# TensorE's order within a tile of a retention stage, and the reads of ranks and scaling of keys that go with it

## The chip, the core and the metric

One core of one Trainium2 chip runs the whole program. The metric is the device time of one execution in microseconds (us). The engines named below are TensorE (PE; its weight loads are listed apart as PEld), VectorE (DVE), ScalarE (ACT), GpSimd (POOL) and SyncE (SP), which here only starts DMAs. Each engine works through its own list of instructions in the order in which they were written, and waits only on semaphores.

## The reference

The computation is a retention layer (attention with a decay in place of a softmax), then a mixture of eight experts with one expert for each token, then a feed-forward network with a squared ReLU.

```python
scores = scale * np.matmul(q, k.transpose(0, 1, 3, 2))     # (8, 8, 576, 64)
Dmat = np.where(rel >= 0, gamma[:, None, None] ** rel[None, :, :], 0.0)
x = np.matmul(scores * Dmat[None, :, :, :], v)             # -> 4608 tokens x 512
logits = x @ w_gate + modality_bias[modality_id]           # 8 experts
e_idx = np.argmax(logits, axis=1)
out[mask] = gate_w[mask, None] * (np.maximum(x[mask] @ w1[e], 0.0) @ w2[e])
h = np.maximum(x @ w_in, 0.0)
return h * h @ w_out
```

## The kernel before

The program has three stages. The first goes over 36 tiles of 128 tokens (`TILES`), all eight heads of a tile at once; the second over tiles of tokens sorted by expert; the third over groups of 512 tokens. The change lies in the first stage alone, which ends near 256 us of the 1526.0.

Nine tiles (`PAIR`) hold two sequences of 576 tokens. I write t for the tile and n for its place among the nine. The tile with n = 4 is the seam, in which one sequence ends and the next begins. A tile with n = 0 has no earlier state to read, and a tile with n = 8 adds none.

What a tile needs from each engine, in the code's names:

- SP loads the tile's q, k and v (`load_tile`) into one of five buffers, and goes on when the outputs of the tile five before it are done. It also loads sixteen pieces of expert weights, one behind each of the loads of tiles 9 to 16 and of 18 to 25.
- POOL multiplies k by the decay (`scale_k`, into one of three buffers `k_s`) and scatters finished rows of x to the region of their expert in HBM (`scatter`, an indirect DMA that POOL itself prepares). For the first tiles it also clears padding rows.
- PE does `scores` (8 matmuls), `transpose_x` of the tile before, `transpose_q` and `transpose_k` of the next, `ranks` of the tile two before, `add_state`, `gate_logits` of the tile before, and `outputs`, whose first eight matmuls read the masked scores and whose last four read the state. The 8 and 4 matmuls of float32 show as 16 and 8 instructions in the trace; `ranks` is two matmuls in bfloat16.
- DVE applies the causal mask to the scores while it copies them out of PSUM (`mask_scores`, two instructions), multiplies the transposed q by its decay (`queries_t`), finds each token's row in its expert's region (`route_b`: the rank from PSUM plus a running `base`, then masked, summed and cast), and picks each token's expert (`route_a`, six short instructions that end in `onehot`). For tiles 18 to 25 and 27 to 34 it also computes the low half of a piece of weights.
- ACT copies the transposed k, the outputs (`xt_a`), the state and the rows of x out of PSUM, and computes the softmax's sum.

`ranks` writes the bank `ps_route`, and so does `gate_logits`, in other columns of it. So `gate_logits` waits until `route_b` of an earlier tile has read the ranks: the count `ROUTE_A + 3` in its wait is the third instruction of `route_b`, which updates `base`. No scheduler takes part: what stands in a loop's body is the order.

Of the kernel before, what the change touches and what calls it, by code (L numbers as in the profile page):

```python
# [9 lines left out]
ALU = mybir.AluOpType  # L10
# [4 lines left out]
P = 128  # L15
BATCH, HEADS, SEQ, HD = 8, 8, 576, 64
TOKENS, DIM = BATCH * SEQ, HEADS * HD
EXPERTS, FF, FF2 = 8, 1024, 2048
# [18 lines left out]
RING = 3  # L37
# [52 lines left out]
def routed_network(nc, q, k, v, modality, w_gate, mod_bias, w1, w2, w_in, w_out, decay, out):  # L90
# [26 lines left out]
    with ExitStack() as ctx:  # L117
# [346 lines left out]
        @block.gpsimd  # L464
        def _(pool):
            pool.memset(wg_sb[:], 0.0).then_inc(s_pool0, 1)
            pool.memset(ident[:], 0.0).then_inc(s_pool0, 1)
            pool.memset(ones[:], 1.0).then_inc(s_pool0, 1)
            pool.wait_ge(s_pool0, 3)
            pool.affine_select(out=ident[:], in_=ident[:], compare_op=ALU.not_equal, fill=1.0, base=0,  # L470
                               pattern=[[-1, P]], channel_multiplier=1).then_inc(s_pool0, 1)

            pool.affine_select(out=causal[:], in_=ones[:], compare_op=ALU.is_ge, fill=0.0, base=0,
                               pattern=[[1, P]], channel_multiplier=-1).then_inc(s_pool0, 1)
            pool.iota(iota_i[:], [[1, SLOTS]], base=0, channel_multiplier=0).then_inc(s_pool0, 1)
            pool.iota(token_i[:], [[P, TILES]], base=0, channel_multiplier=1).then_inc(s_pool0, 1)
            pool.iota(pad_rows[:, :, DIM:ROW].bitcast(I32), [[P, EXPERTS], [0, ROW - DIM]], base=TOKENS, channel_multiplier=1).then_inc(s_pool0, 1)

            def scatter(t):

                r = t % RING
                pool.wait_ge(x_ready, t + 1)
                pool.wait_ge(route_step, ROUTE * (t + 1))
                pool.sem_inc(scatters_begun, 1)
                pool.indirect_dma_start(x_sorted, bass.IndirectOffsetOnAxis(ap=place_i[:, r, :], axis=0),
                                        x_row[r][:], None).then_inc(scattered[r], 16)

            def scale_k(t):
                pool.wait_ge(k_loaded[t % IN_RING], loaded(t))
                if t == 0:  # L490
                    pool.wait_ge(decay_loaded, 16)
                if t >= RING:
                    pool.wait_ge(o_done, t - RING + 1)
                pool.tensor_tensor(
                    k_s[t % RING][:].rearrange("p (h d) -> p h d", h=HEADS),
                    qkv[t % IN_RING][:, 1, :].rearrange("p (h d) -> p h d", h=HEADS),
                    decay_sb[:, t % PAIR, 1, :].unsqueeze(2).broadcast_to([P, HEADS, HD]), ALU.mult).then_inc(k_scaled, 1)

            for t in range(TILES):
                scale_k(t)  # L500
                if t >= 3:
                    scatter(t - 3)
                if 0 < t <= EXPERTS:
                    pool.memset(pad_rows[:, t - 1, 0:DIM], 0.0).then_inc(pads_zeroed, 1)
            for t in range(TILES - 3, TILES):
                scatter(t)


            pool.wait_ge(table_step, TABLE_STEPS)
            count = pool.value_load(table[0:1, T_N:T_N + 1], min_val=SURE, max_val=SLOTS - 1)  # L510
            active = pool.value_load(table[0:1, T_A:T_A + 1], min_val=1, max_val=EXPERTS)

            def load_weights(a):

                e = pool.value_load(table[0:1, bass.ds(T_EID + a, 1)], min_val=0, max_val=EXPERTS - 1)
                pool.wait_ge(w1_h_ready, PIECES * a)
                pool.wait_ge(w1_l_ready, PIECES * a)
                pool.sem_inc(w_begun, 1)
                pool.dma_start(w1_raw, w1_v[e]).then_inc(w1_loaded, 16)
                pool.wait_ge(w2_h_ready, PIECES * a)  # L520
                pool.wait_ge(w2_l_ready, PIECES * a)
                pool.sem_inc(w_begun, 1)
                pool.dma_start(w2_raw, w2_v[e]).then_inc(w2_loaded, 16)

            def load_next_weights(done):
                with pool.If(active > done):
                    load_weights(done.with_bounds(min_val=1, max_val=EXPERTS - 1))

            pool.wait_ge(x_in_loaded[0], 32)
            with pool.If(active > 1):  # L530
                load_weights(1)

            def tile(t, u, i, more):
                pool.wait_ge(y_ready, t + 1)
                pool.sem_inc(y_begun, 1)
                pool.indirect_dma_start(y_rows, bass.IndirectOffsetOnAxis(ap=meta[:, u, 0:1].bitcast(I32), axis=0),  # L536
                                        y_sb[:, u, :], None).then_inc(y_stored[u], 16)

                nxt = pool.value_load(table[0:1, bass.ds(T_SWAP + t, 1)], min_val=0, max_val=EXPERTS - 1)
                with pool.If(nxt > 0):  # L540
                    load_next_weights(nxt + 1)

            expert_tiles(pool, count, tile)
# [180 lines left out]
        def _(dve):  # L724
# [64 lines left out]
            def route_a(t):  # L789
# [3 lines left out]
                if t > 0:  # L793
# [14 lines left out]
                dve.tensor_scalar(onehot[:, 0:EXPERTS], down8[:], chosen[:, 0:1], None, ALU.is_equal)\  # L808
                   .then_inc(route_step, 1)

            def route_b(t):

                r = t % RING
                s0 = ROUTE * t + ROUTE_A
                dve.wait_ge(rank_done, t + 1)
                dve.tensor_tensor(place8[:], ps_route[:, 0:EXPERTS], base[:], ALU.add).then_inc(route_step, 1)  # L816
                dve.wait_ge(route_step, s0 + 1)
                dve.tensor_tensor(place8m[:], place8[:], onehot[:, 0:EXPERTS], ALU.mult).then_inc(route_step, 1)  # L818
                dve.tensor_tensor(base[:], base[:], ps_route[:, P:P + EXPERTS], ALU.add).then_inc(route_step, 1)  # L819
                dve.wait_ge(route_step, s0 + 3)  # L820
                dve.reduce_sum(place_f[:], place8m[:], axis=AX.X).then_inc(route_step, 1)
                dve.wait_ge(route_step, s0 + 4)
                if t >= RING:

                    dve.wait_ge(scattered[r], 16 * (t // RING))
                dve.tensor_copy(place_i[:, r, :], place_f[:]).then_inc(route_step, 1)
                dve.tensor_copy(x_row[r][:, C_TOKEN:C_TOKEN + 1].bitcast(I32), token_i[:, t:t + 1]).then_inc(route_step, 1)

                dve.wait_ge(exp_done, t + 1)
                dve.tensor_scalar(total[:], sum_all[:, t:t + 1], 1e-9, None, ALU.add).then_inc(route_step, 1)  # L830
                dve.wait_ge(route_step, s0 + 7)
                dve.reciprocal(x_row[r][:, C_GATE:C_GATE + 1], total[:]).then_inc(route_step, 1)
# [19 lines left out]
                dve.tensor_tensor(w_l[:, i, :], w_raw[:, i, :], w_h[:, i, :], ALU.subtract).then_inc(first_l, 1)  # L852

            for t in range(TILES):
                mask_scores(t)
                if t == 0:
                    decay_columns(3)
                    decay_columns(4)
                    dve.wait_ge(decay_t_ready, SPREADS)
                if t + 1 < TILES:  # L860
                    queries_t(t + 1)
                if t >= 2:
                    route_b(t - 2)
                if t == 1:
                    set_bias()
                if t // PAIR >= PAIRS - 2 and t % PAIR < KF:
                    first_piece_low(t % PAIR + (t // PAIR - (PAIRS - 2)) * KF)
                if t > 0:
                    route_a(t - 1)
                if t == SEAM:  # L870
                    first_in_line(t - 1)
            dve.wait_ge(route_step, ROUTE * (TILES - 2) + ROUTE_A)
            dve.tensor_copy(early[:], base[:]).then_inc(early_known, 1)
            route_b(TILES - 2)
            route_a(TILES - 1)
            route_b(TILES - 1)

            def x_t_low(t):
# [190 lines left out]
        def _(pe):  # L1069
# [62 lines left out]
            def gate_logits(t):  # L1132
                pe.wait_ge(xt_ready, t + 1)
                if t == 0:
                    pe.wait_ge(s_setup_dma, 48)
                    pe.wait_ge(bias_step, 2)
                else:
                    pe.wait_ge(route_step, ROUTE * (t - 1) + ROUTE_A + 3)
                for m in range(KD):
                    ins = mm(ps_route[:, 2 * P:3 * P], xt_a[:, m, :], wg_sb[:, m, :], start=(m == 0), stop=(m == KD - 1))  # L1140
                ins.then_inc(logits_done, 1)
# [42 lines left out]
            transpose_k(0)  # L1184
            for t in range(TILES):
                scores(t)
                if t == 0:
                    transpose_decay(3)
                    transpose_decay(4)
# [6 lines left out]
                if t + 1 < TILES:  # L1196
                    transpose_q(t + 1)
                    transpose_k(t + 1)
                if t >= 2:
                    ranks(t - 2)  # L1200
                if t % PAIR < PAIR - 1:
                    add_state(t)
                if t > 0:
                    gate_logits(t - 1)
                outputs(t)

            transpose_x(TILES - 1)
# [178 lines left out]
```

## Time and profile before

| | us |
|---|---|
| median of 3 runs | 1527.28 |
| lowest and highest of them | 1527.09 and 1528.81 |
| the profiled execution's own time | 1527.57 |
| its span | 1526.0 |
| PE busy in the span | 1493.1 (98%) |
| PE weight loads busy | 1247.9 (82%) |
| DVE busy | 614.5 (40%) |
| ACT busy | 433.7 (28%) |
| POOL busy | 120.8 (8%) |

Busy times are sums over the whole span. They say which engine is busiest on average, but not what sets the pace of one stage: for that, the starts of the groups of one tile are read in the timeline. The span is the time between the first and last instruction that the profiler saw; the execution's own time is 1.57 us longer.

### The profile page before, as it was taken

How to read it: one execution, taken by the hardware profiler on the slowest of the kernel's cores; microseconds unless marked ns; L12 is line 12 of the kernel's file. 1: busy time of each engine (PE TensorE's matmuls, PEld its weight loads, DVE VectorE, ACT ScalarE, POOL GpSimd, SP SyncE). 2: the span in 40 equal slices, each digit the busy share in tenths (PEclk: the TensorE clock that was granted, in tenths of full speed). 3: DMA queues.
4: the chain of work that ended last, by engine and by line, in shares of the span. 5: the costliest groups of instructions: out<-in, count | busy, mean ns of one | idle time of the engine just before them, and what ended most of it. 6: DMA issues, size and time to landing. Idle time of an engine off the chain costs nothing.

```text
span 1526.0 us, 24960 instructions
## 1 busy us (share of the span) xinstructions
PE 1493.1 (98%) x8553; PEld 1247.9 (82%) x8554; DVE 614.5 (40%) x1308; ACT 433.7 (28%) x805; POOL 120.8 (8%) x134
## 2 busy tenths in 40 slices
PE   8999998999999999998999999999999999999999
PEld 7888886788888888887888888888888888888887
DVE  6888897442224422222543232322323232232322
ACT  4344443321112211121432232222223222222322
POOL 3323321010000000000000000000000000000000
PEclk9999999999999999999999999999999999999999
DMA  9788662641111111112311010010101001010000
GB/s 194 186 201 197 159 140 110 211 152 48 42 42 42 42 42 48 42 51 75 125 42 56 0 55 0 19 36 0 55 0 55 0 18 37 0 55 0 27 0 27
DMA packets 151289, 100.33 MB, mean 66 GB/s; under 512 B 117084, under 2 KB 125440, under 8 KB 151232
## 3 DMA queue, kind: packets, MB, share of 16 engines
q1 hardware_dynamic: 142416, 71.77, 18.1%
q0 software_dynamic: 7952, 27.68, 4.9%
q8 instruction: 34, 0.56, 0.2%
q10 hardware_dynamic: 864, 0.14, 0.1%
q14 instruction: 23, 0.19, 0.0%
HBM read 68.71 MB, written 30.85 MB: 65 GB/s over the span
## 4 chain that ended last, share of the span: by engine, by line
PE 91%; DVE 6%; issue 1%; DMA 1%; SPq 1%; ACT 0%; POOL 0%; POOLq 0%; DVEq 0%; ACTq 0%
PE bank L1071 87%; DVE scores_sb L838 3%; PE bank L1253 2%; DVE q_t L731 1%; PE bank L1224 1%; PE bank L1302 1%; DVE place8m L818 0%; SPq L353 0%; DVE onehot L808 0%; PE bank L1080 0%; DVE first L803 0%; DMA y_in<-y_rows 0%; DMA y_rows<-y_sb,meta 0%; DVE place L816 0%; DVE base L819 0%
## 5 line engine op out<-in xcount | busy, mean ns | idle before, releaser
L1071 PE MATMUL bank<-x2t_h,w2nd 128*128 128x512 f32 x1152 | 376.7, 389 | 1.2 <-DVE x2t_l L1032 1.2
L1071 PE MATMUL bank<-w2nd,sq_h 128*128 128x512 f32 x1152 | 357.2, 391 | 0.0
L1039 DVE TENSOR_TENSOR sq<-relu 128x512 f32<-128x512 f32 x144 | 99.7, 692 | 519.1 <-ACT relu L694 519.1
L1071 PEld LDWEIGHTS bank<-x2t_h,w2nd 128*128 128x128 f32 x1152 | 216.2, 188 | 46.4 <-issue 1.4
L1071 PEld LDWEIGHTS bank<-w2nd,sq_h 128*128 128x128 f32 x1152 | 214.3, 188 | 46.2 <-issue 2.5
L694 ACT ACTIVATE relu<-bank 128x512 f32<-128x512 f32 x144 | 86.2, 598 | 551.4 <-PE bank L1071 551.4
L1071 PE MATMUL bank<-w2nd,sq_l 128*128 128x512 f32 x576 | 224.4, 390 | 0.0
L1071 PE MATMUL bank<-x2t_l,w2nd 128*128 128x512 f32 x576 | 224.1, 389 | 0.0
L1071 PEld LDWEIGHTS bank<-w2nd,sq_l 128*128 128x128 f32 x576 | 108.1, 188 | 22.8
L1071 PEld LDWEIGHTS bank<-x2t_l,w2nd 128*128 128x128 f32 x576 | 108.1, 188 | 22.3
L1071 PE MATMUL bank<-w_h,xt_h 128*128 128x512 f32 x296 | 119.4, 403 | 2.5 <-DVE xt_l L880 2.5
L1071 PE MATMUL bank<-w_h,hidt_h 128*128 128x512 f32 x296 | 119.0, 402 | 1.9 <-DVE hidt_l L977 1.9
L1071 PE MATMUL bank<-w_h,xt_l 128*128 128x512 f32 x296 | 116.2, 393 | 0.0
L1071 PE MATMUL bank<-w_h,hidt_l 128*128 128x512 f32 x296 | 116.0, 392 | 0.0
L1071 PE MATMUL bank<-w_l,xt_h 128*128 128x512 f32 x296 | 115.8, 391 | 0.0
L1071 PE MATMUL bank<-w_l,hidt_h 128*128 128x512 f32 x296 | 115.2, 389 | 0.0
L1044 DVE TENSOR_TENSOR sq_l<-sq,sq_h 128x512 fp32r<-128x512 f32 x144 | 99.8, 693 | 13.0
L701 ACT ACTIVATE sq_h<-relu 128x512 fp32r<-128x512 f32 x144 | 91.2, 633 | 4.6
L634 ACT ACTIVATE hidt_h<-bank 128x512 fp32r<-128x512 f32 x74 | 40.2, 595 | 180.3 <-PE bank L1253 175.7
L1001 DVE TENSOR_SCALAR y_sb<-bank,meta 128x512 f32<-128x512 f32 x37 | 27.8, 751 | 147.3 <-issue 133.2
L885 DVE TENSOR_SCALAR hid<-bank 128x512 f32<-128x512 f32 x37 | 25.6, 691 | 126.2 <-PE bank L1071 126.2
L536 POOL DMA_INDIRECT y_rows<-y_sb,meta x37 | 37.3, 1008 | 402.9 <-DVE y_sb L1001 402.9
(156 smaller groups left out, 1666.4 us busy)
## 6 DMA issues: line engine op xcount, KB each, us to landing
x_in<-x_sorted SPq DMA_DIRECT2D x37, 260.0 KB, 2.7
y_in<-y_rows SPq DMA_DIRECT2D x36, 256.0 KB, 3.8
out<-out_sb SPq DMA_DIRECT2D x36, 256.0 KB, 2.1
qkv<-in_k SPq DMA_DIRECT2D x32, 256.0 KB, 3.2
qkv<-in_q SPq DMA_DIRECT2D x32, 256.0 KB, 4.2
qkv<-in_v SPq DMA_DIRECT2D x32, 256.0 KB
w_raw<-in_moe_w POOLq DMA_DIRECT2D x4, 2048.0 KB, 11.3
w_raw<-in_moe_w SPq DMA_DIRECT2D x16, 256.0 KB
```

Of the source, the lines that this page charges most:

```text
L536: pool.indirect_dma_start(y_rows, bass.IndirectOffsetOnAxis(ap=meta[:, u, 0:1].bitcast(I32), axis=0), y_sb[:, u, :], None).then_inc(y_stor ...
L634: act.activation(hidt_h[:, 4 * j:4 * j + 4, :].rearrange("p k i -> p (k i)"), PT[j][:], ACT.Copy)\
L694: act.activation(relu2[:, c % 2, :], PH2[c % 2][:], ACT.Relu).then_inc(relu2_ready, 1)
L701: act.activation(sq_h[:, c % 2, :], relu2[:, c % 2, :], ACT.Square).then_inc(sq_h_ready, 1)
L731: dve.tensor_tensor(q_t[t % T_RING][:, :, i0:i1], ps_qt[:].rearrange("p (m i) -> p m i", m=HP)[:, :, i0:i1], decay_t[:, :, at0:at0 + i1 - ...
L838: dve.tensor_tensor(scores_sb[:, w, :, :], ps[:].rearrange("p (m i) -> p m i", m=HP), mask[:].unsqueeze(1).broadcast_to([P, HP, P]), ALU.m ...
L885: dve.tensor_scalar(hid[:, 512:1024], PH[1][:], 0.0, None, ALU.max).then_inc(hid_ready[1], 1)
L1001: dve.tensor_scalar(y_sb[:, u, :], PY[:], meta[:, u, 1:2], None, ALU.mult).then_inc(y_ready, 1)
L1039: dve.tensor_tensor(sq[:, c % 2, :], relu2[:, c % 2, :], relu2[:, c % 2, :], ALU.mult).then_inc(sq_ready, 1)
L1044: dve.tensor_tensor(sq_l[:, c % 2, :], sq[:, c % 2, :], sq_h[:, c % 2, :], ALU.subtract).then_inc(sq_l_ready, 1)
L1071: return nc.tensor.matmul(*args, skip_group_check=True, **kw)
L1253: ins = nc.tensor.transpose(PT[j][:, m * P:(m + 1) * P], hid[:, c * P:(c + 1) * P], ident[:])
```

## The change

In each tile, PE now issues `ranks` of tile t-2 straight behind `scores` of tile t, and `gate_logits` ahead of `add_state`. DVE's `route_b` is split: its two reads of the ranks in PSUM become `take_ranks`, which stands at the head of the tile, ahead of `mask_scores`; the rest stays where it was. `gate_logits` therefore waits for step `ROUTE_A + 2`. On POOL, the multiply of k for tile t waits for the scores of tile t-2 instead of for the outputs of tile t-3, and scatters come one place later in its list, so that the multiply of tile t stands ahead of the scatter of tile t-4.

```diff
@@ gpsimd
                 if t >= RING:
-                    pool.wait_ge(o_done, t - RING + 1)
+                    pool.wait_ge(scores_done, t - 1)
...
                 scale_k(t)
-                if t >= 3:
-                    scatter(t - 3)
+                if t >= 4:
+                    scatter(t - 4)
...
@@ vector
+            def take_ranks(t):
+                dve.wait_ge(rank_done, t + 1)
+                dve.tensor_tensor(place8[:], ps_route[:, 0:EXPERTS], base[:], ALU.add).then_inc(route_step, 1)
+                dve.tensor_tensor(base[:], base[:], ps_route[:, P:P + EXPERTS], ALU.add).then_inc(route_step, 1)
             def route_b(t):
                 r = t % RING
                 s0 = ROUTE * t + ROUTE_A
-                dve.wait_ge(rank_done, t + 1)
-                dve.tensor_tensor(place8[:], ps_route[:, 0:EXPERTS], base[:], ALU.add).then_inc(route_step, 1)
-                dve.wait_ge(route_step, s0 + 1)
+                dve.wait_ge(route_step, s0 + 2)
                 dve.tensor_tensor(place8m[:], place8[:], onehot[:, 0:EXPERTS], ALU.mult).then_inc(route_step, 1)
-                dve.tensor_tensor(base[:], base[:], ps_route[:, P:P + EXPERTS], ALU.add).then_inc(route_step, 1)
...
             for t in range(TILES):
+                if t >= 2:
+                    take_ranks(t - 2)
                 mask_scores(t)
...
@@ tensor
-                    pe.wait_ge(route_step, ROUTE * (t - 1) + ROUTE_A + 3)
+                    pe.wait_ge(route_step, ROUTE * (t - 1) + ROUTE_A + 2)
...
                 scores(t)
+                if t >= 2:
+                    ranks(t - 2)
...
-                if t >= 2:
-                    ranks(t - 2)
+                if t > 0:
+                    gate_logits(t - 1)
                 if t % PAIR < PAIR - 1:
                     add_state(t)
-                if t > 0:
-                    gate_logits(t - 1)
                 outputs(t)
```

On PE, a tile before the change, from its scores to its outputs. `onehot,before` and `onehot,ones` are the ranks, `qkv,k_s` is `add_state`, `wg_sb,xt_a` is `gate_logits`, and `ident` marks a transpose.

```order
L1071 MATMUL bank<-q_t_58,k_t_60 128x128 x7
L1121 MATMUL bank<-ident,xt_a 128x128 [waits x_ready,xt_ready]
L1121 MATMUL bank<-ident,xt_a 128x128 x3
L1089 MATMUL bank<-ident,qkv_53 128x128 [waits q_t_ready,q_loaded4]
L1089 MATMUL bank<-ident,qkv_53 128x128 x3
L1097 MATMUL bank<-ident,k_s_55 128x128 [waits k_t_ready,k_scaled]
L1097 MATMUL bank<-ident,k_s_55 128x128 x3
L1071 MATMUL bank<-onehot,before 128x128 [waits route_step]
L1071 MATMUL bank<-onehot,ones 128x128
L1071 MATMUL bank<-qkv_52,k_s_54 64x64 [waits v_loaded3,state_ready]
L1071 MATMUL bank<-qkv_52,k_s_54 64x64 x7
L1071 MATMUL bank<-wg_sb,xt_a 128x128 [waits route_step,xt_ready]
```

The same stretch of PE's list in the changed kernel:

```order
L1080 MATMUL bank<-q_t_58,k_t_60 128x128 x7
L1080 MATMUL bank<-onehot,before 128x128 [waits route_step]
L1080 MATMUL bank<-onehot,ones 128x128
L1130 MATMUL bank<-ident,xt_a 128x128 [waits x_ready,xt_ready]
L1130 MATMUL bank<-ident,xt_a 128x128 x3
L1098 MATMUL bank<-ident,qkv_50 128x128 [waits q_t_ready,q_loaded1]
L1098 MATMUL bank<-ident,qkv_50 128x128 x3
L1106 MATMUL bank<-ident,k_s_54 128x128 [waits k_t_ready,k_scaled]
L1106 MATMUL bank<-ident,k_s_54 128x128 x3
L1080 MATMUL bank<-wg_sb,xt_a 128x128 [waits route_step,xt_ready]
L1080 MATMUL bank<-wg_sb,xt_a 128x128 x3
L1080 MATMUL bank<-qkv_49,k_s_56 64x64 [waits v_loaded0,state_ready]
```

The ranks have moved ahead of three groups of transposes, and the logits ahead of the state update.

On DVE, the head of a tile before the change, from the masks to the update of `base`:

```order
L838 TENSOR_TENSOR scores_sb<-bank,causal 128x512 [waits scores_done]
L838 TENSOR_TENSOR scores_sb<-bank,causal 128x512
L731 TENSOR_TENSOR q_t_57<-bank,decay_t 128x512 [waits q_transposed]
L816 TENSOR_TENSOR place<-bank,base 128x8 [waits rank_done]
L818 TENSOR_TENSOR place8m<-place,onehot 128x8 [waits route_step]
L819 TENSOR_TENSOR base<-base,bank 128x8
L821 TENSOR_REDUCE place_f<-place8m 128x1 [waits route_step]
```

And in the changed kernel:

```order
L815 TENSOR_TENSOR place<-bank,base 128x8 [waits rank_done]
L816 TENSOR_TENSOR base<-base,bank 128x8
L843 TENSOR_TENSOR scores_sb<-bank,causal 128x512 [waits scores_done]
L843 TENSOR_TENSOR scores_sb<-bank,causal 128x512
L732 TENSOR_TENSOR q_t_58<-bank,decay_t 128x512 [waits q_transposed]
L824 TENSOR_TENSOR place8m<-place,onehot 128x8 [waits route_step]
L826 TENSOR_REDUCE place_f<-place8m 128x1 [waits route_step]
```

The two instructions that read the ranks now stand ahead of the masks, which are behind them in DVE's list.

On POOL the rows stand in the same alternation in both kernels; what differs is what the multiply waits for and which tile's scatter follows. Before:

```order
L494 TENSOR_TENSOR k_s_54<-qkv_53,decay_sb 128x512 [waits o_done,k_loaded4]
L485 DMA x_sorted<-x_row_65,place_i 37888x520 [waits x_ready,route_step]
L494 TENSOR_TENSOR k_s_55<-qkv_49,decay_sb 128x512 [waits o_done,k_loaded0]
L485 DMA x_sorted<-x_row_66,place_i 37888x520 [waits x_ready,route_step]
L494 TENSOR_TENSOR k_s_56<-qkv_50,decay_sb 128x512 [waits o_done,k_loaded1]
```

In the changed kernel:

```order
L495 TENSOR_TENSOR k_s_54<-qkv_53,decay_sb 128x512 [waits scores_done,k_loaded4]
L485 DMA x_sorted<-x_row_67,place_i 37888x520 [waits x_ready,route_step]
L495 TENSOR_TENSOR k_s_55<-qkv_49,decay_sb 128x512 [waits scores_done,k_loaded0]
L485 DMA x_sorted<-x_row_65,place_i 37888x520 [waits x_ready,route_step]
L495 TENSOR_TENSOR k_s_56<-qkv_50,decay_sb 128x512 [waits scores_done,k_loaded1]
```

The scatter behind the multiply of tile t is now that of tile t-4, and the multiply starts on the scores of tile t-2.

## Rows read from the trace of the kernel before

**Rows 1.** Waits from 20 to 240 us: engine, line, releaser: us, times, longest
```profile
PE bank L1071 <- DVE base L819: 11.5, 33, 0.9
```
**Rows 2.** Windows: us, busy time of PE, PEld, DVE, ACT, POOL, clock, DMA share, GB/s
```profile
80.00:100.00 20.00, 19.21 (x234) 17.00 (x230) 16.24 (x51) 8.48 (x21) 6.18 (x6) 1.00 0.83 203
```
**Rows 3.** Timeline, one ordinary tile: start, duration, engine, line, operation [idle before]
```profile
102.12 1.16 PE L1071 MATMUL bank<-q_t,k_t 64*128 64x128 f32 x16
...
103.22 0.66 PE L1121 MATMUL bank<-ident,xt_a 128*128 128x128 f32 x4
...
103.33 1.29 DVE L838 TENSOR_TENSOR scores_sb<-bank,causal 128x512 f32<-128x512 f32 x2 [0.38 <-PE bank L1071]
...
103.71 0.60 PE L1089 MATMUL bank<-ident,qkv 128*128 128x128 f32 x4
...
104.15 0.60 PE L1097 MATMUL bank<-ident,k_s 128*128 128x128 f32 x4
...
104.58 0.22 PE L1071 MATMUL bank<-onehot,before 128*128 128x128 bf16 x1
...
104.79 0.69 PE L1071 MATMUL bank<-qkv,k_s 128*64 128x64 f32 x16
...
105.41 0.15 DVE L819 TENSOR_TENSOR base<-base,bank 128x8 f32<-128x8 f32 x1
...
105.71 1.13 PE L1071 MATMUL bank<-wg_sb,xt_a 128*128 128x128 f32 x8 [0.24 <-DVE base L819]
...
106.77 1.09 PE L1071 MATMUL bank<-scores_sb,qkv 128*64 128x128 f32 x16
...
107.80 1.16 PE L1071 MATMUL bank<-q_t,state_sb 128*128 128x128 f32 x8
...
108.88 1.16 PE L1071 MATMUL bank<-q_t,k_t 64*128 64x128 f32 x16
```
**Rows 4.** Timeline, the state update and outputs of tile 0, and the logits in tile 1
```profile
13.63 0.69 PE L1071 MATMUL bank<-qkv,k_s 128*64 128x64 f32 x16
...
14.15 1.05 PE L1071 MATMUL bank<-scores_sb,qkv 128*64 128x128 f32 x16
...
18.57 1.13 PE L1071 MATMUL bank<-wg_sb,xt_a 128*128 128x128 f32 x8 [0.18 <-DVE mod_not L778]
```
**Rows 5.** Timeline, scores of tiles 8, 9, 10 and 11, and DVE beside POOL
```profile
62.31 1.16 PE L1071 MATMUL bank<-q_t,k_t 64*128 64x128 f32 x16
...
69.07 1.16 PE L1071 MATMUL bank<-q_t,k_t 64*128 64x128 f32 x16
...
74.74 1.64 DVE L808 TENSOR_SCALAR onehot<-down,chosen 128x8 bf16<-128x8 f32 x1
74.74 1.16 PE L1071 MATMUL bank<-q_t,k_t 64*128 64x128 f32 x16
75.29 1.05 POOL L494 TENSOR_TENSOR k_s<-qkv,decay_sb 128x512 f32<-128x512 f32 x1
76.29 1.27 DVE L838 TENSOR_TENSOR scores_sb<-bank,causal 128x512 f32<-128x512 f32 x2
...
81.83 1.16 PE L1071 MATMUL bank<-q_t,k_t 64*128 64x128 f32 x16
```
**Rows 6.** Timeline, the last tile, number 35, and the end of the stage
```profile
243.06 1.16 PE L1071 MATMUL bank<-q_t,k_t 64*128 64x128 f32 x16
...
246.05 1.13 PE L1071 MATMUL bank<-wg_sb,xt_a 128*128 128x128 f32 x8 [1.13 <-DVE base L819]
...
250.52 0.91 SPq L362 DMA_DIRECT2D x_in<-x_sorted  x2
...
251.37 1.13 PE L1071 MATMUL bank<-wg_sb,xt_a 128*128 128x128 f32 x8 [0.62 <-DVE base L819]
...
253.75 0.23 PE L1071 MATMUL bank<-onehot,before 128*128 128x128 bf16 x1 [1.24 <-DVE onehot L808]
...
253.87 0.61 PE L1224 MATMUL bank<-ident,x_in 128*128 128x128 f32 x4
```

More of the change, by code:

```diff
@@ L500, in _ @@
                 scale_k(t)
-                if t >= 3:
-                    scatter(t - 3)
+                if t >= 4:
+                    scatter(t - 4)
                 if 0 < t <= EXPERTS:
                     pool.memset(pad_rows[:, t - 1, 0:DIM], 0.0).then_inc(pads_zeroed, 1)
-            for t in range(TILES - 3, TILES):
+            for t in range(TILES - 4, TILES):
                 scatter(t)
@@ L873, in _ @@
             dve.tensor_copy(early[:], base[:]).then_inc(early_known, 1)
+            take_ranks(TILES - 2)
             route_b(TILES - 2)
             route_a(TILES - 1)
+            take_ranks(TILES - 1)
             route_b(TILES - 1)
```

## The prediction

> **What bounds the kernel now.** The view of windows comes first: between 80 and 100 us PE is busy for 19.21 of 20 us, at full clock [rows 2]. So PE nearly sets the pace of the first stage, and what can be won there is what PE still waits for. The view of waits names it: between 20 and 240 us PE waited 33 times, once in every tile, for DVE's update of `base`, and for nothing else [rows 1]. The timeline of one tile then shows where. PE puts the state update at 104.79, DVE updates `base` only at 105.41, because two masks, a `queries_t` and the read of the ranks stand ahead of it, and `gate_logits` starts at 105.71, 0.30 us after that update started [rows 3]. The chain that sets the tile is scores, masks, queries, ranks read, `base`, logits, outputs, next scores: DVE and PE in turn, with PE's transposes and state update hidden beside DVE.
>
> The wait of 11.5 us is not yet the sum, since it is counted from the modelled end of the matmuls before it. I work with distances between starts. In the ordinary tile [rows 3] they are: scores to `transpose_x` 1.10, `transpose_x` to `transpose_q` 0.49, to `transpose_k` 0.44, to ranks 0.43, to `add_state` 0.21, to `gate_logits` 0.92, to outputs 1.06, to the outputs' state part 1.03, to the next scores 1.08. Together 6.76 us.
>
> **The change part by part.** *Ordinary tiles.* `add_state` followed by something that PE does not wait for stands in tile 0: state update at 13.63, outputs at 14.15, so 0.52 us [rows 4]; the 0.92 shrinks to that. The ranks ahead of a group of full-size transposes stand at the end of the stage: 253.75 to 253.87, so 0.12 in place of 0.21 [rows 6]. The rest keeps its distances: the logits behind `transpose_k` are, like the ranks, full-size operands, and I take the 0.43; `add_state` behind the logits has the weights' shape (128x64) that the outputs had there, and I take the 1.06. From the scores' start, the tile becomes: ranks at 1.10, transposes at 1.22, 1.71 and 2.15, logits 2.58, `add_state` 3.64, outputs 4.16, state part 5.19, next scores 6.27. That is 0.49 us less than 6.76. If the ranks keep their 0.21, and the new neighbour behind `transpose_k` costs the same 0.09 more, the tile takes 6.45 and gains 0.31. I take 6.27, since the rows of tile 0 and of the stage's end have the same shapes on both sides of the joint.
>
> *What hides what.* In this order PE must find each input ready. The masks: DVE's first read of the ranks follows their start by about 0.3 (the 0.30 from `base` to the logits is a hand-over of the same sort), its second by 0.08, so the masks, which take 1.29 [rows 3], start near 1.6 and end near 2.9. Outputs want them at 4.16: 1.3 us of cover. In a tile with n = 8 there is no `add_state`, outputs come at 3.64, and 0.7 is left. `base` is updated by 1.6, and the logits want it at 2.58. The masks themselves start about 0.4 later after the scores than now (1.21 in rows 3); that costs nothing as long as this cover stands, and the excess if it doesn't. `transpose_k` wants a multiply that POOL does a whole tile earlier.
>
> *onehot.* The ranks used to stand behind three groups of transposes, which gave `onehot` 2.46 us from the scores' start; now it gets 1.10. If `onehot` is late, everything of the tile queues behind the ranks, and DVE's masks too. At the end of the stage the way from the logits' start (251.37) to the ranks that use them (253.75) is 2.38 [rows 6]. From 2.58 that gives 4.96, and some 0.5 later for the rest of `route_b`, which ends after the masks and queries: 5.5. The next ranks come at 6.27 + 1.10 = 7.37. Even with the delay that rows 5 show, where `onehot` took 1.64 us beside a multiply of POOL, it would be 7.0. After a tile with n = 0, which is 1.08 shorter, the ranks want it at 6.29: free at 5.5, up to 0.7 late if delayed, in three tiles, 2 us at the worst.
>
> *POOL.* Its multiply (1.05 us) now runs from about 1.2 to 2.3 of each tile, beside DVE's reads of the ranks and the masks, and no longer beside `route_a`. In rows 5 a multiply from 75.29 to 76.34 overlapped the start of the masks, which took 1.27 instead of 1.29: masks, with one operand in PSUM, are not delayed, while `onehot` was, until 76.38. The two reads of the ranks have one operand in PSUM as well, but no row has one beside a multiply. From none to a whole multiply: 0 to 1.05 us on the masks, against cover of 1.3; in the three tiles with n = 8 some 0.3 would show. I take 0, and 1 us for the range.
>
> The page SBUF — State Buffer of the Trainium skill (section Who interferes with whom) states that a VectorE instruction with at most one input in SBUF, outside its two-port modes, does not contend with GpSimd. By that rule the reads cost nothing and the sum is the one below; by the whole multiply it would be 1 us less. The masks' row agrees with the rule.
>
> *Other tiles.* There are 33 tiles from 2 to 34. Three have n = 8: 69.07 - 62.31 = 6.76 before [rows 5], and 6.27 - 0.52 = 5.75 after, 1.01 each. The other 30 gain 0.49. Three of these follow a tile with n = 0, where DVE is behind by the late `onehot`: 81.83 - 74.74 = 7.09 [rows 5], so 0.33 more each. In tile 1 the logits wait for `mod_not` [rows 4]; they cannot start earlier, and `add_state`, which was hidden ahead of them, now stands behind: 0.52 lost. In the last tile the wait for `base` is 1.13 [rows 6] and goes; the logits of tile 35 gain another 0.2. But the first sorted rows (`x_in`) are loaded from 250.52, 7.46 after the last scores, when the scatters have landed, and that stays nearly where it is in the tile. Their transposes came at 10.81; the load lets them come about 0.7 earlier at least, the rest of the chain would come 1.3 earlier. I take 1.05.
>
> Sum: 30 x 0.49 + 3 x 0.33 + 3 x 1.01 - 0.52 + 1.05 = 14.7 + 1.0 + 3.0 - 0.5 + 1.05 = 19.2 us. Stages two and three hold the same work in the same order and are moved as a whole. Against the profiled execution: 1527.57 - 19.2 = 1508.4; the median lies 0.3 lower, so 1508.1.
>
> **The rivals.** *Less than that, by joints or by loads.* If the tile takes 6.45, the gain is 0.18 x 33 = 5.9 smaller: 1514.0. The loads could do the same: in rows 2 the DMAs move 203 GB/s, which is 1.37 MB in 6.76 us, and in 6.27 us that needs 219. If 203 were the limit, the 16 tiles with a piece of weights would keep their 6.76: 16 x 0.49 = 7.8, or 1515.9. Against it: the share is 0.83, and loads run about two tiles ahead of their use.
>
> *Slower: the port held through a wait.* In rows 5 `onehot` started at 74.74 and was held until 76.38, the end of the multiply, though the multiply's record only starts at 75.29; the scatter stood right ahead of it. If POOL keeps DVE out from a scatter to the end of the multiply behind it, even while that multiply waits, the change turns this into a stall: the multiply now waits for the scores of the next tile and ends 1.1 + 0.1 + 1.05 = 2.3 after they start, `onehot` ends at 2.5, and the ranks, wanted at 1.10, are 1.4 late in every tile. A tile takes 6.27 + 1.4 = 7.67, 0.9 more than now, times 33: 1557. It decides as soon as `onehot` passes 1.6 into the next tile (0.5 late, the gain of a tile). For it: the held time before the multiply's record. Against: nothing in the trace shows a hold while POOL waits.
>
> The same page and section state that whichever starts first gets the shared pair for its whole instruction; by that a waiting multiply holds nothing, and the time is the forecast's.
>
> *No difference.* For a tile to keep its 6.76, the masks would have to come 1.3 + 0.49 = 1.8 us later than I have them, nearly two whole multiplies of 1.05 [rows 5]; POOL does one at that place.
>
> **How the numbers follow.** The forecast, 19.2 us within about 2 on the good and 5 on the bad side (1506 to 1513.5): 0.74. Smaller gain, 1513.5 to 1520: 0.16. Within 0.2% (3 us, about what a measurement of this kernel can tell from no change): 0.04. Slower through the held port: 0.06. The range leaves out the last two and half of the second: 1505 to 1515.5. Faster 0.90, same 0.04, slower 0.06. The predicted time is the forecast's, 1508.1.
>
> **What would show it.** In the changed profile: scores 6.27 us apart in ordinary tiles, 5.75 from a tile with n = 8, 5.19 from one with n = 0; no wait of PE for `base`; logits 2.58 behind the scores; masks ending ahead of the outputs by over 1 us; `onehot` done before the ranks, with DVE waiting for them. Wrong would be the prediction if PE waits at the ranks for `onehot` (the held port), at the outputs for the masks, at `transpose_k` for k, or if the distances between groups are wider than the rows above without a wait.

## The result and the profile after

The changed kernel takes 1504.25 us (median of 4 runs, 1502.07 to 1506.73) against 1528.05 for the kernel before, run beside it: a ratio of 0.984, interval 0.983 to 0.9855. Its profiled execution took 1503.64 us, 23.9 less than the 1527.57 of before. The direction was as forecast and the mechanisms were mostly right, but the gain was 19.2 in the prediction, and 1504.25 lies 0.75 us below the lower end of the range.

The windows of the changed kernel (columns as in [rows 2]) show PE without a gap, and DVE busy for 11.70 instead of 16.24 us. The difference comes from `first`, an instruction of `route_a`: it took 1.85 us in a tile before, held beside POOL's work, and takes 0.22 now.

```profile
80.00:100.00 20.00, 20.00 (x254) 18.20 (x252) 11.70 (x55) 8.83 (x22) 7.14 (x7) 1.00 0.89 209
```

The timeline of one ordinary tile, with the weight loads (PEld) beside the matmuls:

```profile
99.54 0.97 PEld L1080 LDWEIGHTS bank<-q_t,k_t 64*128 64x128 f32 x16
...
100.64 0.10 PEld L1080 LDWEIGHTS bank<-onehot,before 128*128 128x128 bf16 x1
...
100.71 0.42 PEld L1130 LDWEIGHTS bank<-ident,xt_a 128*128 128x128 f32 x4
...
100.88 1.03 POOL L495 TENSOR_TENSOR k_s<-qkv,decay_sb 128x512 f32<-128x512 f32 x1 [1.39 <-PE bank L1080]
...
100.96 0.17 DVE L815 TENSOR_TENSOR place<-bank,base 128x8 f32<-128x8 f32 x1 [2.01 <-PE bank L1080]
101.04 0.15 DVE L816 TENSOR_TENSOR base<-base,bank 128x8 f32<-128x8 f32 x1
101.10 0.47 PEld L1098 LDWEIGHTS bank<-ident,qkv 128*128 128x128 f32 x4
101.11 1.28 DVE L843 TENSOR_TENSOR scores_sb<-bank,causal 128x512 f32<-128x512 f32 x2
...
101.53 0.47 PEld L1106 LDWEIGHTS bank<-ident,k_s 128*128 128x128 f32 x4
...
101.97 0.97 PEld L1080 LDWEIGHTS bank<-wg_sb,xt_a 128*128 128x128 f32 x8
102.08 1.06 PE L1080 MATMUL bank<-wg_sb,xt_a 128*128 128x128 f32 x8
...
103.06 0.55 PEld L1080 LDWEIGHTS bank<-qkv,k_s 128*64 128x64 f32 x16
103.06 0.69 PE L1080 MATMUL bank<-qkv,k_s 128*64 128x64 f32 x16
...
103.52 0.86 PEld L1080 LDWEIGHTS bank<-scores_sb,qkv 128*64 128x64 f32 x16
103.58 1.04 PE L1080 MATMUL bank<-scores_sb,qkv 128*64 128x128 f32 x16
...
104.55 0.97 PEld L1080 LDWEIGHTS bank<-q_t,state_sb 128*128 128x128 f32 x8 [0.17 <-issue]
...
104.58 1.01 POOL L485 DMA_INDIRECT x_sorted<-x_row,place_i  x1 [2.67 <-issue]
...
104.82 0.23 DVE L809 TENSOR_SCALAR onehot<-down,chosen 128x8 bf16<-128x8 f32 x1
...
105.64 0.97 PEld L1080 LDWEIGHTS bank<-q_t,k_t 64*128 64x128 f32 x16
```

From scores to scores it is 105.64 - 99.54 = 6.10 us, where the prediction had 6.27 and [rows 3] had 6.76. Every step of the tile is in sight: `place` and `base` follow the ranks by 0.3 us, the masks end at 102.39 and are wanted at 103.58 (cover 1.2), `base` is there long before the logits, `onehot` ends at 105.05 while the next ranks stand at 106.7, and DVE now waits for the ranks (2.01 us) instead of PE for DVE. The wait of [rows 1] is gone from all tiles; one of 0.4 us is left behind the last tile.

Tiles with n = 8 take 5.63 us (5.75 predicted), those with n = 0 5.01 (5.19), and the tiles behind these 6.10, where [rows 5] had 7.09. From the scores of tile 2 to those of tile 35 the stage takes 218.61 - 21.62 = 196.99 us:

```profile
21.62 1.16 PE L1080 MATMUL bank<-q_t,k_t 64*128 64x128 f32 x16
...
218.61 1.16 PE L1080 MATMUL bank<-q_t,k_t 64*128 64x128 f32 x16
```

Before it took 243.06 [rows 6] - 21.74 = 221.32. So 24.3 us came from these 33 tiles, where the prediction had 14.7 + 1.0 + 3.0 = 18.7. That 5.6 us is more than the whole miss of 23.9 - 19.2 = 4.7; the rest took 0.9 back.

At the end of the stage, the timeline that answers to [rows 6]:

```profile
225.57 1.13 PE L1080 MATMUL bank<-wg_sb,xt_a 128*128 128x128 f32 x8 [0.42 <-DVE base L816]
...
226.16 0.91 SPq L362 DMA_DIRECT2D x_in<-x_sorted  x2
...
228.13 0.23 PE L1080 MATMUL bank<-onehot,before 128*128 128x128 bf16 x1 [1.43 <-DVE onehot L809]
...
228.93 0.66 PE L1233 MATMUL bank<-ident,x_in 128*128 128x128 f32 x4 [0.51 <-DMA x_in<-x_sorted]
...
231.04 0.77 PE L1080 MATMUL bank<-w_h,xt_h 128*128 128x512 f32 x1 [1.46 <-DVE xt_l L889]
```

The load of sorted rows is now what ends last, as expected: it starts 7.55 us after the last scores (7.46 before), and the transposes of `x_in` come 10.32 after them instead of 10.81.

### The profile page after: what moved, and what is told of

The parts are those of the page before. It is cut to its first block, busy times and chain, and to the rows that moved or that the text cites. A ratio compares the mean times of both kernels' runs of the same rounds, so it can differ in the third digit from the quotient of the medians.

```text
span 1502.1 us, 24960 instructions
## 1 busy us (share of the span) xinstructions
PE 1483.3 (99%) x8553; PEld 1244.9 (83%) x8554; DVE 563.6 (38%) x1308; ACT 433.7 (29%) x805; POOL 120.6 (8%) x134
## 4 chain that ended last, share of the span: by engine, by line
PE 98%; DMA 1%; DVE 0%; ACT 0%; issue 0%; SPq 0%; POOL 0%; POOLq 0%; DVEq 0%; ACTq 0%
PE bank L1080 90%; PE bank L1262 2%; PE bank L1233 1%; PE bank L1098 1%; PE bank L1106 1%; PE bank L1130 1%; PE bank L1311 1%; PE bank L1089 0%; DMA y_in<-y_rows 0%; DMA y_rows<-y_sb,meta 0%; DMA x_sorted<-x_row,place_i 0%; DMA x_in<-x_sorted 0%; DVE xt_l L889 0%; DVE scores_sb L843 0%; ACT L557 0%
```

## The experiments

Each kernel below differs from the one named by the lines shown (`...` stands for lines left out). Times are medians of 4 runs, ratios are to the kernel before, run on the same chip. The lengths of tiles are differences between starts of the scores in the traces.

**One part undone: `add_state` ahead of the logits.** In the changed kernel:

```diff
+                if t % PAIR < PAIR - 1:
+                    add_state(t)
                 if t > 0:
                     gate_logits(t - 1)
-                if t % PAIR < PAIR - 1:
-                    add_state(t)
                 outputs(t)
```

> The changed kernel with one part undone: add_state stands ahead of gate_logits again. Both theories agree that nothing waits here; they differ in how a tile's length is to be summed. Theory A (distances are to be taken between starts of weight loads, all from one kind of row): before, tile 0 has transpose_k to add_state 0.63 by weight loads, and add_state to the next group 0.46, logits to outputs 1.09. A tile is then 6.28 us against 6.10 in the changed kernel, 30 tiles, less 0.5 us back in tile 1: about 1509. Rival B (starts of matmuls, as in the prediction: 0.53, 0.52, 1.06, with 1.10, 0.12, 0.49, 0.44, 1.03, 1.08 for the rest): 6.37 us, about 1512.

1513.68 us (1511.84 to 1514.20), ratio 0.990, interval 0.988 to 0.992. The ordinary tile takes 6.44 us, and between 24 and 229 us PE waits for nobody. So both sums of the expectation fell short, A by 0.16 and B by 0.07. The trace says where (timeline, weight loads of PE):

```profile
100.59 0.47 PEld L1106 LDWEIGHTS bank<-ident,k_s 128*128 128x128 f32 x4
101.23 0.55 PEld L1080 LDWEIGHTS bank<-qkv,k_s 128*64 128x64 f32 x16 [0.17 <-issue]
101.84 0.97 PEld L1080 LDWEIGHTS bank<-wg_sb,xt_a 128*128 128x128 f32 x8
102.93 0.85 PEld L1080 LDWEIGHTS bank<-scores_sb,qkv 128*64 128x64 f32 x16
```

`add_state` takes 0.46 up to the next group when that group has the same 128x64 weights (103.06 to 103.52 in the changed kernel), and 0.61 when 128x128 weights follow. The transposes of k take 0.44 up to the logits and 0.64 up to `add_state`. In theory A I had carried the 0.46 across a change of shape. In this kernel the tile has all the changes of shape that the old order had, and no wait. The changed kernel's 6.10 is 0.34 us shorter, for two changes fewer. Over the 33 tiles: 221.32 before, 229.97 - 23.32 = 206.65 here, 196.99 in the changed kernel. Of the 24.3 us, 14.7 are the removed waits (and the ranks' new place), and 9.7 are shapes put side by side. Both kernels have the same waits in PE's list, so it is not the number of waits that costs the 9.7.

**One part undone: POOL.** In the changed kernel:

```diff
-                    pool.wait_ge(scores_done, t - 1)
+                    pool.wait_ge(o_done, t - RING + 1)
...
-                if t >= 4:
-                    scatter(t - 4)
+                if t >= 3:
+                    scatter(t - 3)
...
-            for t in range(TILES - 4, TILES):
+            for t in range(TILES - 3, TILES):
```

> The changed kernel with POOL's part undone: the multiply of k waits for outputs and stands behind the scatter of the tile three before, as in the kernel before. Theory A: the multiply then starts as soon as the scatter's record ends, and onehot, issued 0.24 us after the scatter starts, is held until the multiply ends, some 0.2 us later than the ranks want it in an ordinary tile and 1.2 us later behind a tile with n = 0: 30 x 0.2 + 3 x 1.2, about 10 us more, 1513. PE would wait at the ranks for onehot. Rival B: the POOL part is idle, since onehot has cover enough: 1504, and no wait of PE at the ranks.

1510.28 us (1509.11 to 1511.39), ratio 0.988, interval 0.987 to 0.990: 6 us of the gain hang on POOL. But not by 0.2 us in every tile. From tile 11 on most ordinary tiles keep 6.10 to 6.13. PE waits for `onehot` in tiles 3 to 9 (the ordinary ones of them take 6.5 to 6.9), in most of which a clearing of padding stands between scatter and multiply, and in the two that follow a tile with n = 0 and a piece of weights (7.21 and 7.22). In tile 10 (6.45) it is the transposes of k that wait, 0.37 us for POOL's multiply. PE's waits from 20 to 250 us (columns as in [rows 1]; one of the ten, of 1.4 us, is behind the last tile and stands in the changed kernel too), and the timeline of one of the two places, with the next ordinary tile:

```profile
PE bank L1080 <- DVE onehot L809: 6.8, 10, 1.4
```

```profile
127.03 1.01 POOL L485 DMA_INDIRECT x_sorted<-x_row,place_i  x1 [3.54 <-DVE logits L797]
...
127.64 1.52 DVE L809 TENSOR_SCALAR onehot<-down,chosen 128x8 bf16<-128x8 f32 x1
128.07 1.05 POOL L495 TENSOR_TENSOR k_s<-qkv,decay_sb 128x512 f32<-128x512 f32 x1
...
129.22 0.23 PE L1080 MATMUL bank<-onehot,before 128*128 128x128 bf16 x1 [1.04 <-DVE onehot L809]
...
133.76 1.52 DVE L809 TENSOR_SCALAR onehot<-down,chosen 128x8 bf16<-128x8 f32 x1
...
135.34 0.23 PE L1080 MATMUL bank<-onehot,before 128*128 128x128 bf16 x1
```

`onehot`, which takes 0.23 us when free, is held for 1.52 until the multiply ends, and PE loses 1.04 us at the ranks. In the ordinary tile behind it `onehot` is held as long, but ends at 135.28, just before the ranks at 135.34, and the tile takes 6.13. In the tiles between 73 and 122 us it is not held at all: issued 0.24 us into the scatter's record, it takes 0.23. These two were what the expectation had wrong. The 0.24 us is not the reason by itself, for in five earlier tiles `onehot` is issued 0.24 us into the record too, and is held.

**One part undone: the reads of the ranks on DVE.** In the changed kernel:

```diff
-                if t >= 2:
-                    take_ranks(t - 2)
                 mask_scores(t)
...
                 if t >= 2:
+                    take_ranks(t - 2)
                     route_b(t - 2)
```

> The changed kernel with DVE's part undone: take_ranks stands behind the masks and queries again, while PE keeps its new order. Theory A (the gain is the removed wait for base, and the early ranks alone bring nothing): base is updated about 3.1 us after the scores start, so the logits, which want it at 2.45, start at 3.4, and now add_state stands behind them instead of filling that time. A tile takes about 6.95 us against 6.10 and 6.76 in the kernel before: 33 x 0.85 = 28 more than the changed kernel, about 1532, slower than before. Rival B (PE's order is what pays, by fewer changes between shapes of weights): about 1504 to 1510.

1535.54 us (1534.46 to 1536.50), ratio 1.004, interval 1.003 to 1.006: slower than the kernel before. The ordinary tile takes 7.02. The logits wait for `base` in every tile, as in [rows 1] but for twice as long, since `add_state` no longer fills the time:

```profile
PE bank L1079 <- DVE base L816: 23.0, 33, 0.8
```

So PE's new order, with POOL's part but without the early reads, is a loss. The early reads carry it.

**One move more: the state part of the outputs ahead of `add_state`.** The changed kernel with `outputs` split:

```diff
                 if t > 0:
                     gate_logits(t - 1)
+                outputs_state(t)
                 if t % PAIR < PAIR - 1:
                     add_state(t)
                 outputs(t)
...
+            def outputs_state(t):
+                n = t % PAIR
+                if t > 0:
+                    pe.wait_ge(xt_ready, t)
+                if n > 0:
+                    rows = EDGE if n == SEAM else P
+                    pe.wait_ge(state_ready, states(t))
+                    for m in range(HP):
+                        mm(ps_o[:, m * P:m * P + rows], state_sb[:, m, :], q_t[t % T_RING][:, m, 0:rows],
+                           start=(m == 0), stop=True)
...
-                if t > 0:
-                    pe.wait_ge(xt_ready, t)
...
                         ins = mm(ps_o[half, m * P:(m + 1) * P], qkv[r][:, 2, head], scores_sb[:, w, m, :],
-                                 start=(m == 0), stop=True)
+                                 start=(n == 0 and m == 0), stop=True)
-                if n > 0:
-
-                    rows = EDGE if n == SEAM else P
-                    pe.wait_ge(state_ready, states(t))
-                    for m in range(HP):
-                        ins = mm(ps_o[:, m * P:m * P + rows], state_sb[:, m, :], q_t[t % T_RING][:, m, 0:rows],
-                                 start=False, stop=True)
```

> The changed kernel with one more move on PE: the four matmuls of outputs that read the state stand ahead of add_state and of those that read the masked scores. Theory A (a group costs its weight loads, and each change from 128 to 64 columns of weights or back exposes 0.12 us or so): one change per tile fewer, a tile of 5.98 instead of 6.10 us, 32 tiles: about 1500.4. Rival B (the distances only move from one joint to another): 6.10 and 1504.

1497.67 us (1496.56 to 1499.96), ratio 0.9795, interval 0.978 to 0.981: 6.6 us less than the changed kernel. The 33 tiles take 214.91 - 23.73 = 191.18 us, 5.8 less. The ordinary tile takes 5.90, even 0.08 less than theory A had. One change of shape is gone and 0.20 us with it (timeline, weight loads):

```profile
101.75 0.97 PEld L1080 LDWEIGHTS bank<-wg_sb,xt_a 128*128 128x128 f32 x8
102.64 0.97 PEld L1080 LDWEIGHTS bank<-q_t,state_sb 128*128 128x128 f32 x8
103.74 0.55 PEld L1080 LDWEIGHTS bank<-qkv,k_s 128*64 128x64 f32 x16
104.20 0.86 PEld L1080 LDWEIGHTS bank<-scores_sb,qkv 128*64 128x64 f32 x16
105.23 0.86 PEld L1080 LDWEIGHTS bank<-q_t,k_t 64*128 64x128 f32 x14 [0.17 <-issue]
```

The eight loads of the logits take 0.89 us up to a group of the same 128x128 shape, and 1.09 up to one of 128x64. PE still waits in none of the ordinary tiles.

**Two changes of shape more.** On the kernel just shown, `add_state` is cut in two, two head pairs on either side of the state part:

```diff
-            def add_state(t):
+            def add_state(t, part):
...
-                for m in range(HP):
+                for m in (2 * part, 2 * part + 1):
...
-                ins.then_inc(state_done, 1)
+                if part == 1:
+                    ins.then_inc(state_done, 1)
...
-                outputs_state(t)
                 if t % PAIR < PAIR - 1:
-                    add_state(t)
+                    add_state(t, 0)
+                outputs_state(t)
+                if t % PAIR < PAIR - 1:
+                    add_state(t, 1)
```

> The order with the state part first, but add_state split in two: two head pairs ahead of the state part, two behind it. Nothing waits more than before, and no matmul is added; the weights' shape changes 128, 64, 128, 64 columns instead of 128, 64, so two changes more in a tile that has both parts (27 tiles of the 33). Theory A (each change costs 0.17 to 0.20 us, since the next weights are not loaded ahead across it): such a tile takes 6.25 to 6.30 us instead of 5.90, 27 x 0.37 = 10 us more, about 1508. Rival B (the gain of the state part's move was cover for a wait): 5.90 and 1498.

1508.47 us (1506.59 to 1512.58), ratio 0.987, interval 0.985 to 0.989. The ordinary tile takes 6.25 instead of 5.90, and tiles without both parts keep their 5.44 and 5.01. The same matmuls with the same operands cost 0.35 us more for two changes, and no wait explains it. The second half of `add_state` repeats waits that were met long before; in the kernel with `add_state` ahead of the logits, two changes more cost 0.34 us without a wait more. Theory A holds.

**The state part first, and in tile 1 the logits behind `add_state`.** In the kernel with the state part first:

```diff
                 if t > 0:
-                    gate_logits(t - 1)
+                    if t > 1:
+                        gate_logits(t - 1)
                 outputs_state(t)
                 if t % PAIR < PAIR - 1:
                     add_state(t)
+                if t == 1:
+                    gate_logits(0)
                 outputs(t)
```

> The order with the state part first, and in tile 1 alone the logits stand behind the state update, since there they wait for mod_not anyway. Theory A: add_state fills that wait, tile 1 goes from about 6.9 to 6.4 us, nothing else moves: about 0.5 us less than the order with the state part first, 1497.2. Rival B: the wait of tile 1 is hidden in the start of the stage and the time stays at 1497.7; a median can't tell these apart, the length of tile 1 in the trace can.

Tile 1 took 6.20 us instead of 6.89, since PE no longer waits there for `mod_not`. The median, 1496.53 us (1495.11 to 1499.46), is the lowest of all, but its ratio of 0.9795, interval 0.978 to 0.981, is the same as that of the kernel with the state part first. Both beat the changed kernel and the kernel before.

**POOL's part alone.** The three edits of POOL's part, in the other direction, on the kernel before:

```diff
-                    pool.wait_ge(o_done, t - RING + 1)
+                    pool.wait_ge(scores_done, t - 1)
...
-                if t >= 3:
-                    scatter(t - 3)
+                if t >= 4:
+                    scatter(t - 4)
...
-            for t in range(TILES - 3, TILES):
+            for t in range(TILES - 4, TILES):
```

> The kernel before with the change's POOL part alone: the multiply of k waits for the scores of tile t-2 and stands ahead of the scatter of tile t-4. Theory A (POOL's part is only what keeps onehot free, which the old order of PE hardly needs): STT and onehot of route_a are no longer held for 1.6 us, and only the tiles behind one with n = 0, now 7.09, 7.32 and 7.32, go back to about 6.76: 1.4 us less than before, 1526.6. Rival B (scaling k earlier is itself worth time): the ordinary tile gets shorter than 6.76.

1527.76 us (median of 10 runs, 1525.22 to 1532.62), ratio 0.9994, interval 0.998 to 1.001: no difference that the times show. The trace shows what A expected: tiles 10, 19 and 28 go from 7.09, 7.32 and 7.32 to 6.76 each, 1.4 us together, and all others stay. `first` of this tile, held 1.86 us before, takes 0.22 (timeline):

```profile
79.68 1.01 POOL L485 DMA_INDIRECT x_sorted<-x_row,place_i  x1 [2.59 <-issue]
79.95 0.22 DVE L803 SCALAR_TENSOR_TENSOR first<-logits,top,down 128x8 f32<-128x8 f32 x1
80.39 0.27 DVE L808 TENSOR_SCALAR onehot<-down,chosen 128x8 bf16<-128x8 f32 x1
...
82.82 1.03 POOL L494 TENSOR_TENSOR k_s<-qkv,decay_sb 128x512 f32<-128x512 f32 x1 [2.13 <-PE bank L1071]
```

## Why the prediction was wrong

**What bounds the kernel, and what the change removes: right.** PE's wait for `base` was the stall, and it went. With the reads undone it came back at 23.0 us in 33 waits, and the kernel was slower than before.

**The length of the ordinary tile: the step that failed.** The prediction made 6.27 us from distances between starts of matmuls, each taken where its neighbours stood in the trace of before; it is 6.10. The 0.17 in 33 tiles is 5.6 us, what was missed in these tiles. The start of a group's first matmul is not a clean mark. Where the group before has the same shape of weights, its own weight load runs ahead of the matmul (101.97 and 102.08 at the logits, 103.52 and 103.58 at the outputs); behind a change of shape both start together (103.06 and 103.06). So the ranks' 0.12 ended in such a lead, and the 0.49 of `transpose_x` behind them began without one: 0.05 was counted twice. The same lead was missed before the outputs (0.52 and 1.03, measured 0.52 and 0.98) and before the logits (1.06, measured 0.98). Weight loads have no such lead to count twice. From [rows 3]'s tile and the two joints of [rows 4] and [rows 6], read as weight loads, the sum would have been 1.09 + 0.07 + 0.39 + 0.44 + 0.44 + 1.09 + 0.46 + 1.02 + 1.09 = 6.09. It was made when the result was known, but these are the rows of before that the prediction should have stood on.

```profile
13.63 0.55 PEld L1071 LDWEIGHTS bank<-qkv,k_s 128*64 128x64 f32 x16 [0.17 <-issue]
14.09 0.86 PEld L1071 LDWEIGHTS bank<-scores_sb,qkv 128*64 128x64 f32 x16
...
105.68 0.97 PEld L1071 LDWEIGHTS bank<-wg_sb,xt_a 128*128 128x128 f32 x8 [0.34 <-issue]
106.77 0.85 PEld L1071 LDWEIGHTS bank<-scores_sb,qkv 128*64 128x64 f32 x16
107.79 0.97 PEld L1071 LDWEIGHTS bank<-q_t,state_sb 128*128 128x128 f32 x8 [0.17 <-issue]
108.88 0.97 PEld L1071 LDWEIGHTS bank<-q_t,k_t 64*128 64x128 f32 x16
```

From these, `add_state` to outputs is 0.46, logits to a 128x64 group 1.09, outputs to state part 1.02, and that to the scores 1.09. The prediction took the 0.92 behind `add_state` for a wait and a floor of 0.52. By weight loads it was 0.89; with the old shapes and no wait it is 0.61, and with like shapes 0.46. So 0.28 of it was the wait and 0.15 a change of shape, and the prediction never asked what the other changes of shape cost.

**The range.** Its bad side was thought of (joints dearer than the rows), its good side was not; it should have reached as far below 6.27 as above, to about 1502.

**Masks, `base`, `onehot`: right.** Cover was 1.2, 0.8 and 1.7 us. The reads of the ranks beside POOL's multiply took 0.17 and 0.15 us, so the 0 that I took was right, and the extra microsecond in the range was not needed. This is also what the Trainium skill's page SBUF — State Buffer (section Who interferes with whom) states for VectorE instructions with at most one input in SBUF, outside the two-port modes. The row that the 0 was taken from was thin: the multiply of [rows 5] overlapped the masks by 0.05 us. In the changed kernel a multiply lies across both reads and most of the masks (100.88 to 101.91), which take 1.28.

**The other tiles.** n = 8: 1.13 gained instead of 1.01, and the tiles behind n = 0 gained 0.99 to 1.22 instead of 0.82. The first is the same mis-sized joints, the second also the two late tiles that already took 7.32 and that I had not looked at. Tile 1 lost 7.08 - 6.62 = 0.46, 0.52 predicted.

**The end of the stage: right in kind.** The load of `x_in` bounds it now. From the last scores to the first expert matmul it is 231.04 - 218.61 = 12.43 us, against 256.26 - 243.06 = 13.20 before: of the 1.05 predicted, 0.77. By then 25.2 us were gained, and the spans differ by 23.9, so 1.3 us were given back later. The prediction moved stages two and three as a whole and had nothing there. The first expert matmuls are not the place: between 230 and 240 us the mean granted clock is 0.66, where the ten microseconds that hold them before have 0.83, but at 279 us of the kernel before the lead (how much earlier the same matmul starts now) is 25.3 again, and at 703 it is 25.4. It is lost at the turn to the third stage, and at 730 us it is 23.7. There the granted clock is 0.80 and 0.85 in the changed kernel (695 to 700 and 700 to 705 us) and 1.00 in the kernel before (720 to 730); both means below 1 hold stretches at half the full clock, where the same matmul takes 0.63 us instead of 0.39. First before, then changed:

```profile
723.65 0.39 PE L1071 MATMUL bank<-x2t_l,w2nd 128*128 128x512 f32 x1
```

```profile
698.88 0.63 PE L1080 MATMUL bank<-x2t_l,w2nd 128*128 128x512 f32 x1
```

Just ahead of these matmuls PE had waited 1.18 us for the same instruction of DVE in both kernels. Why the clock fell in one of them alone stays open.

**The port held through a wait: wrong, shown so.** In 14 tiles of the changed kernel, between 120 and 206 us, a scatter held `onehot`, but only to the end of its own record, while the multiply behind it was still waiting for the scores. In this one `onehot` is done at 152.90, the scatter's record ends at 152.92, and the multiply starts at 154.31:

```profile
151.91 1.01 POOL L485 DMA_INDIRECT x_sorted<-x_row,place_i  x1 [2.67 <-issue]
...
152.52 0.38 DVE L809 TENSOR_SCALAR onehot<-down,chosen 128x8 bf16<-128x8 f32 x1
...
154.31 1.03 POOL L495 TENSOR_TENSOR k_s<-qkv,decay_sb 128x512 f32<-128x512 f32 x1 [1.39 <-PE bank L1080]
```

**Loads as the limit: wrong.** The DMAs move 209 GB/s between 80 and 100 us, above the 203 of [rows 2]. Tiles with a piece of weights take 6.10 us like the others, and PE waits for no load in the 33 tiles.

## What to carry to other kernels

On PE, sum a new order from the starts of weight loads, and count the changes between shapes of weights (128x128, 128x64, 64x128): here each cost 0.15 to 0.20 us with no wait in sight, and grouping like with like gave 9.7 of 24.3 us and then 5.8 more. A read of PSUM that frees a bank for PE belongs ahead of the long copies on its engine; here PE's new order without it was slower than the old. A reordering that takes away an instruction's cover (here `onehot` at the ranks) makes holds dear that cost nothing before, so what another engine does beside it has to move with it.

## What the runs showed of the hardware

- A change of weight shape on PE costs time even when nothing waits. Two changes more cost 0.35 us, one fewer gave 0.20, two fewer 0.34. Across a change, the record of the next weight load starts with its first matmul's and not ahead of it. The Trainium skill's page TensorEngine Tiling (Array Packing), section Key Properties, states that changing the tiling mode drains the engine. If a change of weight shape is such a change of mode, the runs agree and price it; that it is a drain they can't show.
- `onehot` (bfloat16 output), where a scatter held it, came free at the end of the scatter's record if the multiply behind it waited (14 tiles of the changed kernel, 0.38 us instead of 0.23). If the multiply followed at once it came free at the multiply's end, after 1.52 to 1.89 us, and after up to 2.57 with a clearing of padding between. What decides whether it is held is open: issued 0.24 us into the record, it went through in some tiles and was held in others of the same kernel.
- `first` (two inputs in SBUF) was issued 0.27 us into the scatter's record in both cases. It took 1.85 us in the kernel before, where the multiply followed at once, and 0.22 us with POOL's part alone, where the multiply waits. The scatter by itself never held it.
- The first microseconds vary. In two of the kernels above, the scores of tile 0 took 2.08 us instead of 1.16 in the profiled execution, and tile 0 took 6.1 to 6.2 instead of 4.48. The granted clock is 1.00 there in both cases, and the cause is open. Whether it is part of the spread of 2 to 7 us between runs of one kernel can't be told from one profile of each.
